# Wider moving operands for the output and state products, router logits in another PSUM bank, and late w1 loads in column halves

### Which function is being tuned?

```python
# attention: q, k, v, o_gate (4, 8, 768, 40); i_gate, f_gate (4, 8, 768)
for t in range(S):
    m_new = np.maximum(f_gate[:, :, t] + m, i_gate[:, :, t])
    f_stab = np.exp(f_gate[:, :, t] + m - m_new)
    i_stab = np.exp(i_gate[:, :, t] - m_new)
    C = f_stab * C + i_stab * einsum('bhd,bhe->bhde', vt, kt)
    n = f_stab * n + i_stab * kt
    y[:, :, t] = o * (C q) / max(|n q|, 1)
# moe: x (3072, 320), w1 (8, 320, 1024), w2 (8, 1024, 320)
expert_idx = argmax(x @ w_gate); gate_w = softmax(x @ w_gate)[expert_idx]
out[mask_e] = gate_w * (relu(x_e @ w1[e]) @ w2[e])
# moe2: phi (320, 32), 4 slots for each of 8 experts
slot_input = softmax(x @ phi, axis=0).T @ x
slot_out_e = relu(slot_input_e @ w1[e]) @ w2[e]
return softmax(x @ phi, axis=1) @ slot_out
```

### What does the change do?

Each output product takes the values of its own head and of the next, 82 columns (the last head 41), and writes 82 columns of `bank[5]`; the product of the next head then overwrites the upper 41. The state products do the same in `bank[7]`: head `h` takes `wv` of heads `h` and `h + 1`, and the next product into these partitions overwrites the upper 41 columns; twelve of sixteen instructions are wide. The router writes `bank[7][:, 2P:3P]`, the transpose of its logits `bank[7][:, 3P:4P]`; both stand behind the outputs of their pass, with waits that keep engines from touching that bank at once, and the x transposes lose their waits for the logits. ScalarE copies the state before it reads logits. The w1 of the soft experts is laid out by column halves in DRAM and on chip, each half is loaded by two DMAs, and for experts 6 and 7 the first halves of both go first, with a semaphore for each half (experts 0 to 3 keep one for both, waited for at 64).

```diff
-        soft_in = [[sem(f"soft_w1_in{n}"), sem(f"soft_w2a_in{n}"), sem(f"soft_w2b_in{n}")] for n in range(E)]
+        soft_in = [[sem(f"soft_{part_}_in{n}") for part_ in ("w2a", "w2b", "w1a", "w1b")[:3 + n // 4]] for n in range(E)]
...
-            def load_soft_w1(e):
-
-                raw, there = soft_place(e), soft_in[e][0]
-                sp.dma_start(raw[:, 0:2 * F], v1_main[e]).then_inc(there, 16)
-                sp.dma_start(raw[0:KD[2][1], 2 * F:W1N], v1_rest[e]).then_inc(there, 16)
+            def load_soft_w1(e, halves=(0, 1)):
+                for x in halves:
+                    a, there = x * W1N // 2, soft_in[e][2 + x * (e // GRP)]
+                    sp.dma_start(soft_place(e)[:, a:a + F], v1_main[e][:, x * F:(x + 1) * F]).then_inc(there, 16)
+                    sp.dma_start(soft_place(e)[0:KD[2][1], a + F:a + W1N // 2], v1_rest[e][:, x * F // 2:(x + 1) * F // 2]).then_inc(there, 16)
...
             sp.wait_ge(soft_h, 2)
-            load_soft_w1(6)
-            load_soft_w1(7)
+            for x in range(2):
+                load_soft_w1(6, (x,))
+                load_soft_w1(7, (x,))
...
+                if 1 <= i <= STATES:
+                    state_blocks(i - 1)
                 if i >= 7 and (i - 3) % B == 0:
                     logit_rows((i - 3) // B - 1)
                 if i >= 8 and (i - 3) % B == 1:
                     logits((i - 3) // B - 1)
-                if 1 <= i <= STATES:
-                    state_blocks(i - 1)
...
                 for h in range(H):
-                    last = mm(bank[5][:, h * DA:(h + 1) * DA], pr[i % 2][h % 2][:, h // 2, :], vt[i % 3][:, h, :], start=True, stop=True)
+                    z = min(h + 2, H)
+                    last = mm(bank[5][:, h * DA:z * DA], pr[i % 2][h % 2][:, h // 2, :], vt[i % 3][:, h:z, :].rearrange("p h d -> p (h d)"),
+                              start=True, stop=True)
...
                 pe.wait_ge(wv_ready, i + 1)
-                if i > 0:
-                    pe.wait_ge(state_ready, i)
                 for n in range(NP):
                     for a in range(2):
                         h = 2 * n + a
-                        last = mm(bank[7][a * HD:(a + 1) * HD, n * DA:(n + 1) * DA], kt[i % 3][:, h * D:h * D + HD], wv[i % 2][:, h, :],
-                                  start=True, stop=True)
+                        z = min(n + 2, NP)
+                        last = mm(bank[7][a * HD:(a + 1) * HD, n * DA:z * DA], kt[i % 3][:, h * D:h * D + HD],
+                                  wv[i % 2][:, h:h + z - n, :].rearrange("p h d -> p (h d)"), start=True, stop=True)
...
-                if i >= B and i % B == 0:
-                    pe.wait_ge(lgT_ready, i // B)
-                if i >= B and i % B == 1:
-                    pe.wait_ge(lg_copied, i // B)
                 three_transposes(bank[2], xs[i % 3]).then_inc(x_tr, 1)
...
+                if 1 <= i <= NT:
+                    outputs(i - 1)
+                if 2 <= i <= STATES + 1:
+                    pe.wait_ge(state_ready, i - 1)
                 if i >= 7 and (i - 3) % B == 0:
...
                 if i >= 8 and (i - 3) % B == 1:
                     logit_transpose((i - 3) // B - 1)
-                if i == 0:
-                    gate_columns()
-                if 1 <= i <= NT:
-                    outputs(i - 1)
                 if 1 <= i <= STATES:
                     if i == 1:
                         pe.wait_ge(g_ready, 1)
+                    if i >= 8 and (i - 3) % B == 1:
+                        pe.wait_ge(lgT_ready, (i - 3) // B)
+                    if i >= 9 and (i - 3) % B == 2:
+                        pe.wait_ge(lg_copied, (i - 3) // B)
                     new_state(i - 1)
...
-                for e in range(GRP * q, GRP * (q + 1)):
-                    pe.wait_ge(soft_in[e][0], 32)
                 for g in range(2):
+                    for e in range(GRP * q, GRP * (q + 1)):
+                        pe.wait_ge(soft_in[e][2 + q * g], 32 if q else 64)
```

More of the change, by code:

```diff
@@ L400, in load_soft_w2 @@
                     a, z = x * W2N // 2, (x + 1) * W2N // 2
-                    sp.dma_start(soft_place(e)[:, W1N + a:W1N + z], v2[e][:, a:z]).then_inc(soft_in[e][1 + x], 16)
+                    sp.dma_start(soft_place(e)[:, W1N + a:W1N + z], v2[e][:, a:z]).then_inc(soft_in[e][x], 16)
             def load_soft(e):
@@ L692, in logit_rows @@
                     act.wait_ge(lg_tr, g_)
-                s.activation(lgT, bank[2][:, 3 * P:4 * P], ACT.Copy).then_inc(lgT_ready, 1)
+                s.activation(lgT, bank[7][:, 2 * P:3 * P], ACT.Copy).then_inc(lgT_ready, 1)
             def logits(g_):
@@ L697, in logits @@
                 s.activation(lg1[:, :, :].rearrange("p e (b c) -> p b e c", c=C)[:, :, :, g_],
-                             bank[2][:, 3 * P:4 * P].rearrange("p (b e) -> p b e", b=B)[:, :, 0:E], ACT.Copy).then_inc(lg_copied, 1)
+                             bank[7][:, 3 * P:4 * P].rearrange("p (b e) -> p b e", b=B)[:, :, 0:E], ACT.Copy).then_inc(lg_copied, 1)
             HIGH_PIECES = [(0, 0, 1024), (0, 1024, 2048), (0, 2048, W1N), (1, W1N, W1N + 1280), (1, W1N + 1280, WN)]
@@ L1228, in router @@
                     for b in range(B):
-                        last = mm(bank[2][b * 32:(b + 1) * 32, 3 * P:4 * P], wg[:, kk, :], xTs[b][:, kk, :], start=(kk == 0), stop=(kk == 2))
+                        last = mm(bank[7][b * 32:(b + 1) * 32, 2 * P:3 * P], wg[:, kk, :], xTs[b][:, kk, :], start=(kk == 0), stop=(kk == 2))
                 last.then_inc(lg_done, 1)
@@ L1233, in logit_transpose @@
                 pe.wait_ge(lgT_ready, g_ + 1)
-                pe.wait_ge(xT_ready, min(B * (g_ + 1) + 1, NT))
                 if g_ > 0:
                     pe.wait_ge(lg_copied, g_)
-                tr(bank[2][:, 3 * P:4 * P], lgT, ident[:, :]).then_inc(lg_tr, 1)
+                tr(bank[7][:, 3 * P:4 * P], lgT, ident[:, :]).then_inc(lg_tr, 1)
             def gate_columns():
@@ L1258, in _ @@
                     scores(i)
+                if i == 0:
+                    gate_columns()
+                if 1 <= i <= NT:
+                    outputs(i - 1)
+                if 2 <= i <= STATES + 1:
+                    pe.wait_ge(state_ready, i - 1)
                 if i >= 7 and (i - 3) % B == 0:
@@ L1461, in soft1 @@
                             last = mm(bank[g][i * SLOTS:i * SLOTS + PER, :], s_T[0:n, kk, PER * e:PER * (e + 1)],
-                                      soft_place(e)[0:n, kk * F + g * 512:kk * F + (g + 1) * 512], start=(kk == 0), stop=(kk == 2))
+                                      soft_place(e)[0:n, g * W1N // 2 + kk * 512:g * W1N // 2 + (kk + 1) * 512], start=(kk == 0), stop=(kk == 2))
                     last.then_inc(soft_h, 1)
@@ L1478, in soft2 @@
                         for e in range(GRP * q, GRP * (q + 1)):
-                            pe.wait_ge(soft_in[e][1 + kk // (NF // 2)], 16)
+                            pe.wait_ge(soft_in[e][kk // (NF // 2)], 16)
                     for i in range(GRP):
@@ L1543, in _token_rows, with _by_column_halves @@
     return np.ascontiguousarray(np.concatenate([a.reshape(a.shape[0], P, -1) for a in parts], axis=2))
+def _by_column_halves(rows, parts):
+    split = rows.reshape(rows.shape[0], rows.shape[1], parts, 2, -1).transpose(0, 1, 3, 2, 4)
+    return np.ascontiguousarray(split.reshape(rows.shape))
 def kernel(**inputs):
@@ L1560 @@
         a = _np.asarray(inputs[first])
-        laid.append((first + "_main", _partition_rows(a[:, :2 * P])))
+        main = _partition_rows(a[:, :2 * P])
+        laid.append((first + "_main", _by_column_halves(main, 2) if first == "moe2_w1" else main))
         laid.append((first + "_rest", _np.ascontiguousarray(a[:, 2 * P:])))
```

### Where does the old version spend its time?

How to read it: one execution, slowest core, us unless ns; L and a number is a source line. 1 busy time by engine, 2 the same in 40 slices (tenths; PEclk the granted TensorE clock), 3 DMA queues, 4 the chain that set the end, 5 groups by cost and what they waited for, 6 DMA issues and landing times.

```text
span 602.2 us, 11312 instructions
## 1 busy us (share of the span) xinstructions
PE 523.0 (87%) x3819; PEld 443.8 (74%) x3820; DVE 325.1 (54%) x547; ACT 194.1 (32%) x424; POOL 328.0 (54%) x301
## 2 busy tenths in 40 slices
PE   0599999989999258999999999999999999979483
PEld 0389888878898146989898898989888989862222
DVE  7445677876744573634747757574554333342113
ACT  2233554646630221232333323232323232220003
POOL 2465768778644315755997868685297442102000
PEclk9999999999755557999999999999999999998887
DMA  6026789888720004348160606050230650039927
GB/s 207 0 67 218 222 264 272 266 260 266 232 86 22 11 18 114 89 111 223 68 213 16 208 22 202 22 202 22 90 117 20 213 182 16 2 114 359 340 92 262
DMA packets 28447, 86.22 MB, mean 143 GB/s; under 512 B 4464, under 2 KB 14816, under 8 KB 25344
## 3 DMA queue, kind: packets, MB, share of 16 engines
q1 hardware_dynamic: 21616, 75.07, 38.5%
q0 software_dynamic: 2480, 5.59, 3.7%
q10 hardware_dynamic: 4320, 5.15, 2.5%
HBM read 72.67 MB, written 8.37 MB: 135 GB/s over the span
## 4 chain that ended last, share of the span: by engine, by line
PE 73%; DVE 13%; issue 5%; DMA 4%; POOL 2%; ACT 1%; SPq 0%; DVEq 0%; ACTq 0%; POOLq 0%
PE bank L1192 8%; PE bank L1332 7%; PE bank L1334 6%; PE bank L1333 6%; PE bank L1315 5%; PE bank L1209 5%; PE bank L1317 4%; PE bank L1316 4%; PE bank L1176 4%; PE bank L1343 4%; PE bank L1187 3%; PE bank L1357 3%; DVE gates L1040 2%; PE bank L1319 2%; PE bank L1461 2%
## 5 line engine op out<-in xcount | busy, mean ns | idle before, releaser
L1332 PE MATMUL bank<-W_high,h_high 128*128 x248 | 79.1, 319 | 1.7 <-DVE h_low L1065 1.6
L626 POOL TENSOR_TENSOR W_high<-W,ones 128x3072 fp32r<-128x3072 f32 (+1 forms) x12 | 58.6, 4885 | 37.8 <-PE bank L1334 37.7
L1334 PE MATMUL bank<-W_low,h_high 128*128 x248 | 76.4, 308 | 0.0
L1333 PE MATMUL bank<-W_high,h_low 128*128 x248 | 76.4, 308 | 0.0
L592 POOL TENSOR_TENSOR W_low<-W,W_high 128x3072 fp32r<-128x3072 f32 (+1 forms) x12 | 74.9, 6238 | 0.9
L776 ACT ACTIVATE h_high<-bank 128x512 fp32r<-128x512 f32 x62 | 33.7, 595 | 123.7 <-PE bank L1343 119.5
L874 DVE RECIPROCAL hb<-hb 128x320 f32<-128x320 f32 x24 | 51.7, 2153 | 27.9 <-POOL hb L530 27.9
L635 POOL DMA_INDIRECT combine_slots<-gates,back_i x31 | 29.8, 960 | 60.3 <-ACT gates L764 37.3
L1192 PE MATMUL bank<-ys 128*128 128x41 f32 x384 | 59.4, 325 | 0.0
L1192 PEld LDWEIGHTS bank<-ys 128*128 128x128 f32 x384 | 57.9, 238 | 0.9 <-issue 0.9
L1315 PE MATMUL bank<-W_high,x_high 128*128 x124 | 52.8, 426 | 4.9 <-DVE x_high L1048 2.5
(11 more groups left out here) (245 smaller groups left out, 1090.6 us busy)
## 6 DMA issues: line engine op xcount, KB each, us to landing
W<-in_moe_w_main_dram SPq DMA_DIRECT2D x13, 1024.0 KB, 6.0
ys<-in_kvo_rows_dram SPq DMA_DIRECT2D x24, 484.0 KB, 5.5
ys<-in_qk_columns_dram SPq DMA_DIRECT2D x24, 448.0 KB, 4.2
W<-in_moe_w_rows_dram SPq DMA_DIRECT2D x8, 1280.0 KB, 9.2
W<-in_moe_w_rows_dram SPq DMA_DIRECT2D x10, 640.0 KB, 8.8
W<-in_moe_w_rest_dram SPq DMA_DIRECT2D x21, 256.0 KB, 6.7
xs<-ys ACTq DMA_DIRECT2D x29, 160.0 KB, 2.1
x_tokens<-xs SPq DMA_DIRECT2D x24, 160.0 KB, 4.9
```

What stands on the lines that cost most here:

```text
L626: g.tensor_tensor(W_high[:, columns(e % 2, part_)], w, ones[:, 0:1].broadcast_to(list(w.shape)), ALU.mult).then_inc(high_ready, 1)
L1332: mm(dst, h_high[:, kk, :], high, start=(kk == 0), stop=False)
L1333: mm(dst, h_low[:, kk, :], high, start=False, stop=False)
L1334: last = mm(dst, h_high[:, kk, :], w2_at(W_low, slot, kk), start=False, stop=(kk == NF - 1))
```

### What were the times without the change?

| what | value |
|---|---|
| median of three runs | 611.08 us |
| the three runs | 603.78, 611.08, 613.95 us |
| the profiled execution | 603.99 us |
| its span in the trace | 602.2 us |
| mean granted clock | 0.921 |

### Faster or slower?

Faster: a run takes 3.5% less time than it did.

The changed kernel takes 585.23 us (median of four runs, 585.13 to 588.87) where the kernel before took 609.41 on the same chip (603.78, 607.75, 611.08, 613.95). The ratio is 0.9647, with a 95% interval of 0.9562 to 0.9733: faster. The forecast was 586.0. The profiled run took 585.13 us, its span is 583.3 us and its mean granted clock 0.947 (0.921 before).

The account below looks back on a forecast made before the run. Bounds: TensorE at half clock early and late in attention, nearly equal TensorE and VectorE/GpSimd loops between, late w1 at the end. 5.2 - 2.0 + 9.9 + 1.3 + 4.0 = 18.4 us off 603.99 gives 585.6, forecast 586, range 577 to 602.

Parts of the forecast that it names:

- The clock decides: Attention: with richer products the high clock level starts earlier, at 48 us, and holds until attention ends.
- The forecast of 48: Clock rise in attention expected at 48 us, the middle between the first dense group (about 39) and the old rise (63).
- the first term: Start of attention up to output product 5: reached at 64.8 us against 69.98, 5.2 us won.
- Rival 1: Columns don't matter to the clock; it rises at 63 and falls at 158.7 as before: 606.8 us, up to 613; chance 0.11.
- Until attention ends: The high clock level holds to the end of attention; output products 19 to 23 win 9.9 us, the last 1.3.
- The price of a wider product: TensorE in attention: 41 more columns cost 22 ns high, 32 low; a step 0.49 us more high, 0.74 low.
- Steps at the high level: Output products 5 to 19: fourteen steps of 5.92 us plus 4.6 and 1.5 make 89.0 against 86.97, 2.0 us lost.
- Rival 3: Slower: ScalarE's late logits read makes the state product wait over 1 us, clock falls at about 130: 630 us; chance 0.05.
- The end: Late w1 of experts 6 and 7: first halves land some 4 us earlier, last half as now; 4.0 us won.
- Rival 4: The w1 halves bring nothing because their landings interleave: 589.6 us; chance counted within the forecast's 0.68.
- the last steps: Attention's output products 19 to 23 at the high clock level: 23.6 us against 33.47, 9.9 us won.
- A rise only at 63: Clock rises in attention no earlier than before: 6.7 us more, giving 592; part of a rival with chance 0.16.

Follow-up runs that it names:

- e2: Kernel before, with TensorE's expert number clamped and only output and state products widened to 82 columns; router and w1 loads as before: 590.58 us, ratio 0.9854.
- e12: Kernel before, with the clamp and only the router's products moved behind the outputs and to the other bank; narrow products, whole w1: 597.74 us, ratio 0.9886.
- e3: Changed kernel with the clamp and both products narrow (41 columns); moved router and w1 halves stay: 599.83 us, ratio 0.9874.
- e4: Changed kernel with the clamp and the soft experts' w1 loaded whole as before; wide products and moved router stay: 592.46 us.
- e7: Changed kernel with the clamp and the old-state product split into sixteen instructions of 41 columns in place of eight of 82: 597.21 us.
- e6: Changed kernel with the clamp and each w1 half of all eight experts loaded as one zero-padded transfer of 128 rows of 6 KB: 578.99 us.
- e5: Changed kernel with the clamp and output products of three heads (123 columns) in place of 82; state products stay at 82: 580.61 us.

### Why was the prediction right, and where it was not?

**The clock decides: right.** 3.6 + 9.5 + 1.6 us of the 18.9 come from attention's two low stretches. That wide products bring an earlier rise is shown: with both narrow, the rise is at 63, 73 and 95 us; with both wide, at 54 to 64; with three heads, at 34 to 36. The forecast of 48 was a middle between two bounds and came 6 us too early. In the timeline this costs 2.5 us in the third step (7.62 for 5.1) and 0.5 in the fourth; 1.1 come back from the first two, which have free columns (7.92 for 8.48), and 0.4 from the fifth: together about the 1.6 us that the first term is off. Rival 1 fell with e2, where only the columns change.

**Why the clock held at 158: half right.** The prediction gave the credit to the columns and the missing idle time together. Each alone is enough: the columns without the move (e2) held until 173, the move without the columns (e12, e3) until 172 and 177. They do not add: e2 is at 590.6 us and e4, with the move on top, at 592.5. Rival 1's use of the Trainium skill ("TensorE: Matmul & The Clock Gate", "Why this matters for your kernels", drops come from idle gaps) is not borne out for the stall, which stands in e2 with 0.96 us and no fall behind it; the falls that are there came behind idle times hardly longer, 1.04 us before and 1.24 us after. "Until attention ends" was too much for the changed kernel: its level fell for 6.8 us at 167, which costs 3.34 - 1.77 + 1.73 - 1.05 + 1.44 - 0.86 = 2.8 us on the chain. What in the move brings the hold (the stall gone, the router's place, or the steps' new rhythm) was not taken apart.

**The price of a wider product: wrong.** The step that failed is "So 41 more columns cost 22 ns high and 32 ns low", read off L1187 as 1.05 / 8. That group begins with a hand-over of 0.19 us from the scores, which eight instructions share; e7 shows 108 ns each, and the changed kernel's own chain has the group at 0.85 / 8 = 106 ns at 174.04, where it stands behind transposes and not behind scores. L1194 at 82 columns measured 1.77 / 16 = 111 ns, and at 123 columns the same 1.92 us for sixteen in the timeline. The Trainium skill (same page, LDWEIGHTS) gives a load of 128 stationary columns as 128 / 1.2 = 107 ns. The trace at the high level agrees with the load as the bound for 41, 82 and 123 moving columns; at the low level the same product takes 3.56 / 16 = 222 ns, twice that. For the state products, 64 stationary columns in pairs, moving columns do count: 0.60 to 0.68 us, 0.08 us and not the predicted 0.18.

**Steps at the high level: wrong in sign.** With free columns the 5.92 us of a step never came about; VectorE and GpSimd's 5.6 us rule, with the moved router's stall gone: 84.49 us for fourteen steps, 2.5 won where 2.0 were predicted lost. e2, with the router in its old place and the same columns, takes 86.9 us for them, and e12, with the move and narrow columns, 83.0, so these 2.5 us are the move's. Rival 3's wait on ScalarE's read never showed: there was cover.

**The end: wrong in size.** The step was "so the last half lands as now", and the first halves "some 4 us earlier". They landed 0.6 us earlier, and the last ones 3.8 us later (13.5 and 17.9 against 14.1 us after the first issue). Rival 4 put such a loss down to interleaving. The landings show another cause, in the loads ahead on the same queue. The last two w2 transfers of expert 5, before and after, issued at 550.4 and 551.1, and at 534.3 and 535.0 us:

```profile
DMA to landing us min/median/max: 10.0/10.5/11.0
DMA to landing us min/median/max: 10.7/11.6/12.5
```

The last of them lands 10.7 us after the first soft product before and 14.2 after, 3.5 us later. Counted from there, the first halves of experts 6 and 7 land after 5.1 us, the last after 9.4, and the whole w1 of before after 9.2. So the order of the halves does bring the 4.1 us that were forecast, and the queue ahead takes 3.5 of them back. The step that failed is the cost of the two more issues for each of experts 0 to 5, "hidden behind DMA queues that are full". The queues are not full when the load of experts 3 and 4 begins (windows of 5 us that start 15 us ahead of the first soft product, before and after, columns as in rows 2):

```profile
536.40:541.40 5.00, 2.27 (x13) 1.28 (x13) 4.03 (x12) 1.37 (x4) 0.00 (x0) 0.96 0.92 288
518.30:523.30 5.00, 2.50 (x16) 1.72 (x17) 4.14 (x14) 1.10 (x3) 0.00 (x0) 0.87 0.78 222
```

Expert 3's last transfer lands 3.1 us later by the same clock, 0.8 of them from a later first issue. The other kernels bear it out: expert 5 is there 10.7 to 11.0 us after the first soft product in the four with whole w1, 12.6 to 14.7 in the seven with halves in two transfers, 10.0 to 11.3 in the three with one-piece halves.

The rate did not suffer from halving the rows: 2.62 MB in 9.4 us are 279 GB/s, in 9.2 us 285. e6 moves 3.15 MB in 7.5 us, 419 GB/s, all at a DMA share of about 1; a full share was read as a fixed rate. Of e6's 6.0 us (11.9 for 17.9), 4.1 are the shorter queue ahead and 1.9 the faster transfer. Longer rows are not the reason (8 KB rows stand behind the 285), so the transfers onto 64 partitions are the suspect; no run changes them alone.

The total came out within 1 us by luck, because errors cancel: 4.5 us too much charged for columns and stalls, against 1.6, 0.4 and 3.2 us too much expected from the rise, the last steps and the end. One price among the rivals is too low by the prediction's own numbers: "A rise only at 63" is put at 6.7 us, where the 5.2 won and rival 1's 4 x 0.74 make 8.2. The narrower spread (4 us for 10) came as predicted, and came with the columns: e2 has 3 us, e3 and e12, both narrow, have 17 and 19 (e4, with both wide, has 10).

### What carries over to other kernels?

An fp32 product of 128 stationary columns cost the same 109 to 111 ns with 41, 82 and 123 moving columns here, and the added columns paid, since the clock rose sooner. Don't divide a short group's time by its count to get a price: take two groups of different length, and their difference. And a full DMA share is not a rate: read GB/s beside it, for a load in one piece onto all 128 partitions went at 419 GB/s where one split into a 128- and a 64-partition part went at 279 to 285. And more transfers for the same bytes are not free where the queue has just begun to fill: what stands last on it pays.

### What did the runs show of the hardware?

TensorE ran busy in 26.22 of 27.30 us (27.0 to 54.3) at the low level all the same, with products of 82 columns, and in e3, with 41, the low level lasted until 95 us: a busy engine by its record is not enough to be granted the high level here, while e5's same instructions with 123 columns, starting at the same 31.8 us, got it at 36. Its fall at 167 us followed one of the last steps, which have no state product, and this idle time in the timeline of TensorE, while idle times of 1 us in e2 had no fall behind them:

```profile
165.63 1.16 PE L1177 MATMUL bank<-ys 48*128 48x128 f32 x16 [1.24 <-DVE ys L884]
```

Runs of the kernel before differ by up to 42 us on one chip (597.86 to 640.14), those of the kernels with wide outputs and wide state by 1 to 10.
